# Token loads on two partition sets and two queues, and batch 1's middle Fourier stages as three products of halves

**Trace summary.** One profiled execution on the slowest core, in us unless ns is written; L12 is line 12 of the kernel. 1 busy time (PEld: TensorE's weight loads), 2 busy tenths in 40 slices (PEclk: granted clock), 3 DMA queues, 4 the chain that ended last, 5 costly groups with the idle time before them and its releaser, 6 DMA issues.

```text
span 1233.5 us, 13676 instructions
## 1 busy us (share of the span) xinstructions
PE 1207.0 (98%) x5358; PEld 984.1 (80%) x5358; DVE 692.3 (56%) x1155; ACT 317.8 (26%) x518; POOL 24.3 (2%) x28
## 2 busy tenths in 40 slices
PE   6889999999999999999999999999999999999998
PEld 2348888888888877888888988888888888889887
DVE  0456566546546656666654654654654654664665
ACT  3633322212212333232221221221221221221221
POOL 0310000000000000000000000000000000000000
PEclk9989999999999999999999999999999999999999
DMA  9978100000200142031200100000100000000000
GB/s 243 381 213 286 55 1 20 18 1 8 83 1 1 42 120 77 1 111 52 47 18 1 23 16 1 20 18 1 23 18 1 6 29 1 1 15 4 1 18 15
DMA packets 33631, 61.24 MB, mean 50 GB/s; under 512 B 2720, under 2 KB 22144, under 8 KB 32192
## 3 DMA queue, kind: packets, MB, share of 16 engines
q1 hardware_dynamic: 31616, 53.95, 14.7%
q0 software_dynamic: 1664, 6.16, 1.2%
q10 hardware_dynamic: 288, 0.27, 0.1%
HBM read 41.63 MB, written 18.74 MB: 49 GB/s over the span
## 4 chain that ended last, share of the span: by engine, by line
PE 94%; DMA 4%; ACT 1%; SPq 0%; DVE 0%; issue 0%; POOL 0%; ACTq 0%; DVEq 0%; POOLq 0%
PE pre L800 17%; PE pre L801 17%; PE pre L802 17%; PE acc L800 12%; PE acc L802 12%; PE acc L801 12%; PE fft L775 3%; DMA x_fg<-x_dram 2%; PE fft L763 1%; PE fft L747 1%; ACT pre L513 1%; DMA b_main<-a_scratch 1%; DMA a_scratch<-a_fg 0%; DMA d_in<-c_scratch 0%; ACT b_main L520 0%; SPq L348 0%
## 5 line engine op out<-in xcount | busy, mean ns | idle before, releaser
L681 DVE TENSOR_TENSOR gated<-sig,pre 128x512 f32<-128x512 f32 (+1 forms) x336 | 227.3, 677 | 413.5 <-PE pre L802 257.7
L559 ACT ACTIVATE sig<-pre 128x512 f32<-128x512 f32 (+1 forms) x336 | 198.3, 590 | 797.5 <-PE pre L802 788.4
L688 DVE TENSOR_TENSOR gl<-gated,gh 128x512 fp32r<-128x512 f32 (+1 forms) x336 | 229.0, 682 | 11.6
L800 PE MATMUL pre<-xh,w1h 128*128 128x512 f32 (+1 forms) x528 | 204.2, 387 | 2.4 <-DVE xl L661 1.4
L801 PE MATMUL pre<-xl,w1h 128*128 128x512 f32 (+1 forms) x528 | 203.9, 386 | 0.0
L802 PE MATMUL pre<-xh,w1l 128*128 128x512 f32 (+1 forms) x528 | 203.8, 386 | 0.0
L686 DVE CAST gh<-gated 128x512 fp32r<-128x512 f32 (+1 forms) x336 | 141.8, 422 | 35.8 <-DVE gated L681 1.8
L800 PE MATMUL acc<-gh,w2h 128*128 128x512 f32 (+1 forms) x384 | 150.5, 392 | 0.0
L802 PE MATMUL acc<-gh,w2l 128*128 128x512 f32 (+1 forms) x384 | 148.0, 385 | 0.0
L800 PE MATMUL pre<-yh,w2h 128*128 128x512 f32 (+1 forms) x384 | 148.0, 385 | 0.0
L801 PE MATMUL acc<-gl,w2h 128*128 128x512 f32 (+1 forms) x384 | 147.9, 385 | 0.0
(11 more groups left out here) (76 smaller groups left out, 903.2 us busy)
## 6 DMA issues: line engine op xcount, KB each, us to landing
x_fg<-x_dram SPq DMA_DIRECT2D x8, 768.0 KB, 16.1
filt_bg<-filt_dram SPq DMA_DIRECT2D x12, 512.0 KB, 3.9
out_dram<-y_sb POOLq DMA_DIRECT2D x10, 512.0 KB, 3.1
w_raw<-w_dram SPq DMA_DIRECT2D x4, 1024.0 KB, 7.8
d_in<-c_scratch SPq DMA_DIRECT2D x12, 288.0 KB, 4.0
a_scratch<-a_fg SPq DMA_DIRECT2D x16, 192.0 KB, 12.0
filt_fg<-filt_dram SPq DMA_DIRECT2D x3, 1024.0 KB, 12.9
w_raw<-w_dram SPq DMA_DIRECT2D x6, 512.0 KB, 6.2
```

The source lines that it names most:

```text
L559: nc.scalar.activation(sig[:, n % 2, 0:w], pre[:, bank, 0:w], ACT.Sigmoid, scale=scale).then_inc(sig_ready, 1)
L681: nc.vector.tensor_tensor(gated[:, n % 2, 0:w], sig[:, n % 2, 0:w], pre[:, other, 0:w], ALU.mult).then_inc(gated_ready, 1)
L688: nc.vector.tensor_tensor(gl[:, n % RING, 0:w], gated[:, n % 2, 0:w], gh[:, n % RING, 0:w].bitcast(F32), ALU.subtract).then_inc(split_read ...
L800: nc.tensor.matmul(dst, wh, h, start=start, stop=False)
```

**Timings so far.**

- median of the runs: 1234.74 us
- the profiled execution: 1235.3 us
- its span: 1233.5 us
- TensorE (PE) busy: 1207.0 us, 98%
- VectorE (DVE) busy: 692.3 us, 56%
- ScalarE (ACT) busy: 317.8 us, 26%
- PE busy in 0 to 80 us, by stretches of 20 us: 13.43, 16.25, 15.09, 16.73 us
- PE busy from 100 to 1200 us: all of it
- granted clock in 0 to 40, 40 to 60, 60 to 80, 80 to 100 us: 1.00, 0.91, 0.98, 0.85
- PE's wait for d_in, ahead of the first stage D: 2.08 us, until 77.14 us
- PE's wait for the second part of w1l: 0.96 us, until 90.62 us
- DMA traffic: 61.24 MB, of them 27.70 MB in the first 100 us

**Task.**

```python
batch, seq, dim = 2, 3008, 256            # x; layer 1: 256 -> 1536 -> 256; layer 2: 256 -> 2048 -> 256
y = np.fft.irfft(np.fft.rfft(x, axis=1) * (filt_r + 1j * filt_i), n=seq, axis=1).reshape(6016, 256)
y = (1 / (1 + exp(-(y @ w_gate))) * (y @ w_val)) @ w_out
h = y @ w_in
out = (h * (1 / (1 + exp(-1.702 * h)))) @ w_out2
```

**Change tried.** Tokens: the odd pieces of the load go to partitions 32 to 127 instead of 0 to 95, on the scalar engine's queue; the even ones stay on the sync engine's queue. Stage A multiplies the odd pieces by a matrix rolled by 32 rows, and VectorE zeroes the 32 rows above them. The last early store of batch 0's spectrum and the first load of `d_in` are split between the two queues. Two matmuls whose output isn't used stand before the first stage D. In the first tile the next part of the layer 1 weights is split ahead of the chunk's gating, not after it. Batch 1's stages B and C become three fp32r products each, with the matrices and the data split by ScalarE (high) and VectorE (low); their places move by one chunk, and the final C of each half by two. `gated` shares the memory of `sig`. The buffers that this needs are placed anew. The diff, cut to its core:

```diff
--- before.py
+++ after.py
@@ places of the middle stages of batch 1
-    if phase in ((1, 4), (1, 5)) and f % 2 == 0:
+    if phase in ((1, 4), (1, 5)) and f % 2 == 1:
         return BC_CHUNKS + 6 * (phase[1] - 4) + f // 2
...
+def b_split_place(phase, f):
+
+    return b_place(phase, f + 1)
+
+
+def prod_split_place(phase, f):
+
     if phase in ((1, 4), (1, 5)) and f % 2 == 0 and f > 0:
-        return BC_CHUNKS + 6 * (phase[1] - 4) + f // 2 - 1
+        return b_place(phase, f - 1)
     if phase in ((2, 3), (2, 4)) and f == 1:
-        return BC_CHUNKS + 6 * (phase[1] - 3) + 5
+        return c_place(phase, 3)
...
+SHIFT = P - 2 * ROWS
...
-    return np.concatenate([mat_a, mat_b, mat_c, mat_d], axis=1).astype(np.float32)
+    return np.concatenate([mat_a, mat_b, mat_c, mat_d, np.roll(mat_a, SHIFT, axis=0)], axis=1).astype(np.float32)
@@ buffers
-        sig, gated = at("sig", [2, TT]), at("gated", [2, TT])
+        sig = at("sig", [2, TT])
+        gated = sig
...
+        mat_a, mat_a_low = mats[0:2 * ROWS, 0, 0:2 * SLOTS], mat_low[:, 0:2 * SLOTS]
@@ sync engine's queue
-                for r in range(2):
+                for r in range(2 if k1 < K2 else 1):
                     sp.dma_start(c_dram[0, 0:EARLY, r * K2 + k0:r * K2 + k1, :],
...
-                for h in range(2):
+                for h in range(2 if t else 1):
                     sp.dma_start(d_in[h * SLOTS:(h + 1) * SLOTS, 0:n, :],
...
-            for p in range(X_PIECES):
+            for p in range(0, X_PIECES, 2):
                 load_x(p)
@@ scalar engine
+            def load_x(p):
+                n = NH // X_PIECES
+                act.dma_start(x_fg[SHIFT:P, p * n:(p + 1) * n, :, :],
+                              x_rows[p, :, :, :, :]).then_inc(x_loaded[p], 16)
+
+            load_x(1)
+            act.dma_start(mat_low[:, :], mats_in[:, 4 * P:5 * P]).then_inc(mats_loaded, 16)
             act.dma_start(sign[:, :], sign_in).then_inc(sign_loaded, 16)
+            for p in range(3, X_PIECES, 2):
+                load_x(p)
...
+            def high_of_mats():
+                nc.scalar.copy(mat_bh[:, :], mat_b).then_inc(mat_high, 1)
+                nc.scalar.copy(mat_ch[:, :], mat_c).then_inc(mat_high, 1)
+
+            def high_of_b(j):
+                act.wait_ge(bb_loaded[j % 2], 16 * ((j - BC_CHUNKS) // 2 + 1))
+                act.wait_ge(b_done, j)
+                nc.scalar.copy(bh_bg[:, :, :], b_bg[:, j % 2, :, :]).then_inc(bh_ready, 1)
+
+            def high_of_prod(j):
+                act.wait_ge(sum_bg_ready, j + 1 - BC_CHUNKS)
+                nc.scalar.copy(prodh_bg[:, :, :], prod_bg[:, :, :]).then_inc(prodh_ready, 1)
...
+            k0 = C_PIECES[-1][0]
+            act.wait_ge(c_evac, BC_CHUNKS)
+            act.dma_start(c_dram[0, 0:EARLY, K2 + k0:2 * K2, :],
+                          spectrum(k0, K2)[M1:M1 + EARLY, :, :]).then_inc(c0_stored, 16)
+            act.wait_ge(c0_stored, 32 * len(C_PIECES))
+            n = len(pairs_of(0))
+            act.dma_start(d_in[SLOTS:2 * SLOTS, 0:n, :],
+                          c_dram[0, :, :, :].rearrange("(i h) s c -> h s i c", h=2)[1, :, 0:n, :]
+                          ).then_inc(d_loaded, 16)
...
                 if n >= 2:
-                    act.wait_ge(gated_ready, n - 1)
+                    act.wait_ge(split_ready, n - 1)
...
+                    if phase == (1, 0) and f % 2 == 0 and f // 2 + 1 < W1_UNITS:
+                        high_of_w1(f // 2 + 1)
                     gate(phase, f)
@@ vector engine
+            def low_of_b(j):
+                dve.wait_ge(bh_ready, j + 1 - BC_CHUNKS)
+                nc.vector.tensor_tensor(bl_bg[:, j % 2, :, :], b_bg[:, j % 2, :, :], bh_bg[:, :, :].bitcast(F32),
+                                        ALU.subtract).then_inc(bl_ready, 1)
+
+            def low_of_prod(j):
+                dve.wait_ge(prodh_ready, j + 1 - BC_CHUNKS)
+                nc.vector.tensor_tensor(prodl_bg[:, :, :], prod_bg[:, :, :], prodh_bg[:, :, :].bitcast(F32),
+                                        ALU.subtract).then_inc(prod_ready, 1)
...
+            for p in range(1, X_PIECES, 2):
+                nc.vector.memset(x_fg[0:SHIFT, p * n:(p + 1) * n, :, :], 0.0).then_inc(zeroed, 1)
...
-                    gated_chunk(phase, f)
                     if phase == (1, 0) and f % 2 == 0 and f // 2 + 1 < W1_UNITS:
                         low_of_w1(f // 2 + 1)
+                    gated_chunk(phase, f)
@@ tensor engine
+                mat, rows = (mat_a_low, P) if piece % 2 else (mat_a, 2 * ROWS)
+                nc.tensor.matmul(pair(a_bank(a)[0:2 * SLOTS, :]), mat, x_fg[0:rows, i:i + 2, a // A_CHUNKS, :],
...
-                nc.tensor.matmul(b_bank(j), mat_b, flat(b_in(j)), start=True, stop=True).then_inc(b_done, 1)
+                    products(b_bank(j), mat_bh[:, :], mat_bl[:, :], flat(bh_bg[:, :, :]),
+                             flat(bl_bg[:, j % 2, :, :]), True, True).then_inc(b_done, 1)
...
+                    products(c_bank(j), mat_ch[:, :], mat_cl[:, :], flat(prodh_bg[:, :, :]),
+                             flat(prodl_bg[:, :, :]), True, True).then_inc(c_done, 1)
...
-            pe.wait_ge(mats_loaded, 16)
+            pe.wait_ge(mats_loaded, 32)
...
+            for _ in range(2):
+                nc.tensor.matmul(acc[:, 0, :], mat_b, flat(mats[:, 0:4, :]), start=True, stop=True)
             for k in range(KD):
                 stage_d(0, k)
```

More of the change, by code:

```diff
@@ L104, in c_place @@
 def c_place(phase, f):
+    if phase in ((1, 4), (1, 5)) and f % 2 == 1 and f > 1:
+        return BC_CHUNKS + 6 * (phase[1] - 4) + f // 2 - 1
+    if phase in ((2, 3), (2, 4)) and f == 3:
+        return BC_CHUNKS + 6 * (phase[1] - 3) + 5
+    return None
+def b_split_place(phase, f):
+    return b_place(phase, f + 1)
+def prod_split_place(phase, f):
     if phase in ((1, 4), (1, 5)) and f % 2 == 0 and f > 0:
-        return BC_CHUNKS + 6 * (phase[1] - 4) + f // 2 - 1
+        return b_place(phase, f - 1)
     if phase in ((2, 3), (2, 4)) and f == 1:
-        return BC_CHUNKS + 6 * (phase[1] - 3) + 5
+        return c_place(phase, 3)
     return None
@@ L189, in spectral_mlp @@
         align()
+        mats_place = place[0]
         mats = at("mats", [4, P])
@@ L209, in spectral_mlp @@
         c_bg = at("c_bg", [2, DIM])
-        d_in = at("d_in", [7, DIM])
+        bh_bg = at("bh_bg", [2, DIM], F32R)
+        mat_ch = at("mat_ch", [P], F32R)
+        align()
+        d_place_at = bg_place + 22 * 1024
+        assert place[0] <= d_place_at
+        place[0] = d_place_at
+        d_in = at("d_in", [7, DIM])
+        place[0] = mats_place
+        mat_bh, mat_bl = at("mat_bh", [P], F32R), at("mat_bl", [P], F32R)
+        mat_cl = at("mat_cl", [P], F32R)
+        place[0] = bg_place
+        align()
+        assert place[0] == bg_place
+        place[0] += 8 * 1024
+        bl_bg = at("bl_bg", [2, 2, DIM], F32R)
+        prodh_bg = at("prodh_bg", [2, DIM], F32R)
+        prodl_bg = at("prodl_bg", [2, DIM], F32R)
         place[0] = w1_place
@@ L225, in spectral_mlp @@
         b_tail = at("b_tail", [K2 - MAIN, DIM])
-        place[0] = bg_place
+        mat_low = at("mat_low", [P])
+        b_place_at = place[0]
         b_main = at("b_main", [MAIN, DIM])
-        place[0] = bg_place
+        assert place[0] <= d_place_at
+        place[0] = b_place_at
         idle_fg = at("idle_fg", [TT])
@@ L233, in spectral_mlp @@
         pre, acc, fft = psum("pre", 4), psum("acc", 2), psum("fft", 2)
-        mat_a = mats[0:2 * ROWS, 0, 0:2 * SLOTS]
+        mat_a, mat_a_low = mats[0:2 * ROWS, 0, 0:2 * SLOTS], mat_low[:, 0:2 * SLOTS]
         mat_b, mat_c = mats[:, 1, :], mats[:, 2, :]
@@ L317, in spectral_mlp @@
         sign_ready = sem("sign_ready")
+        mat_high, mat_split = sem("mat_high"), sem("mat_split")
+        bh_ready, bl_ready = sem("bh_ready"), sem("bl_ready")
+        sum_bg_ready, prodh_ready = sem("sum_bg_ready"), sem("prodh_ready")
         b_done, swap_ready, direct_ready = sem("b_done"), sem("swap_ready"), sem("direct_ready")
@@ L491, in _ @@
         def _(act):
-            act.dma_start(mats[:, :, :], mats_in.rearrange("p (m n) -> p m n", m=4)).then_inc(mats_loaded, 16)
+            act.dma_start(mats[:, :, :], mats_in[:, 0:4 * P].rearrange("p (m n) -> p m n", m=4)
+                          ).then_inc(mats_loaded, 16)
+            def load_x(p):
[4 more added lines that the diff above has]
+            act.dma_start(mat_low[:, :], mats_in[:, 4 * P:5 * P]).then_inc(mats_loaded, 16)
             act.dma_start(sign[:, :], sign_in).then_inc(sign_loaded, 16)
+            for p in range(3, X_PIECES, 2):
+                load_x(p)
             act.wait_ge(sign_loaded, 16)
@@ L507, in swap_halves @@
                 if j > BC_CHUNKS:
-                    act.wait_ge(prod_ready, j - BC_CHUNKS)
+                    act.wait_ge(c_done, j)
                 if j == 0:
@@ L591, in _ @@
                             high_of_y(0)
```

(43 more changed lines are left out.)

**Effect.** The edit hardly moved the run time (-0.25%).

| | before | after |
|---|---|---|
| median of 13 runs each | 1234.39 us (1233.14 to 1235.78) | 1231.62 us (1230.25 to 1234.08) |
| ratio | | 0.9975, 95% interval 0.9967 to 0.9983 |
| the profiled execution, its span | 1235.3, 1233.5 us | 1230.69, 1228.9 us |
| stage A's first matmul | 7.17 us | 17.75 us |
| stage A's last result of batch 0 out of PSUM | 32.21 us | 34.85 us |

The change saves 2.8 us, not 13. The last three rows say where: up to the first product of layer 1 nothing was saved at all; 3.1 us were saved from there to the first product into `acc`, and 1.5 us in all the rest. (The three parts add up to the 4.6 us between the two spans.

A forecast was written before the change was run, and what follows sets the result against it. TensorE hardly rests from about 87 us; before that, the transfer chain bounds. Savings of 7 + 0.7 + 1.3 + 0.8 + 4.2 = 14 us, less half a microsecond for new waits, gave 1221.2 us, range 1216.5 to 1228.

The forecast's parts named there:

- At some 400 GB/s the 6.3 MB would take 16 us: Token loads ahead of stage A: off 96 partitions at 243 GB/s, they would near the 412 GB/s of later transfers.
- this rival: Token loads: two partition sets in flight don't add up, rate stays near 243 GB/s, nothing saved there, 1228 us; one in five.
- I count 7 us saved: Token loads and stage A: with faster loads, stage A limits at 8 x 1.97 us after a later start; 7 us saved.
- the forecast's slow case: Whole kernel: loads keep their rate, later start costs 3 us, twelve middle steps each wait 1 us for splits; 1238 us.
- A start 3 us later: Stage A's start: 3 us later, because its rolled matrix queues behind a token piece.
- The second queue for the last store and for half of `d_in` (stage D's input), 0.7 us: Transfers between the early spectrum and stage D: splitting the last store and `d_in` saves two issues, 0.7 us.
- Two idle matmuls before stage D keep the clock up, 1.3 us: In the wait for `d_in`: they may keep TensorE's clock up, sparing products at 0.43 us instead of 0.24; 1.3 us.
- Splitting the next weights before gating, 0.8 us: Layer 1 weights in the first tile: splitting them before gating takes 0.8 us off a wait.
- Three products in place of a full fp32 stage, 4.2 us: Batch 1's stages B and C: three products cost TensorE 0.68 us against 0.86; 24 stages save 4.2 us.
- for small new waits: Whole kernel: half a microsecond taken off the summed savings for small waits that the change adds.
- Gated over its sigmoid costs nothing: Shared memory of `gated` and `sig`: costs nothing while the split follows at once.

**Why the prediction was wrong, and what was right.**

The forecast was 1221.2 us, 13 us faster, with a range up to 1228; measured were 1231.62 us, 2.8 us faster. **The main cause: moving half of the token pieces to other partitions and another queue cost 2.9 us where it was to save 7.** With the token loads alone put back as they were, the changed kernel took 1228.75 us, and these 9.9 us are most of the 10.4 between forecast and measurement.

*"At some 400 GB/s the 6.3 MB would take 16 us": this step failed.* It took the 412 GB/s of other transfers as the rate that the tokens would reach once both partition sets were in use. Those transfers were stores from SBUF (the on-chip memory) to DRAM and filter loads; for the first 3.8 us stores alone, at 418 GB/s. The two sets moved 257 GB/s between 10 and 20 us on two queues, 269 on one queue, and one set moved 262 in the changed kernel: no gain from the second set, however it is queued. Single transfers that span all 128 partitions moved the same bytes at 399 and 403 GB/s, with rows of 8 or 6 KB, and in the kernel before brought layer 1's first product from 82.1 to 74 us and the time to 1227.92 us, or 1226.89 us in one run, though with stage A working on other data. So the premise, that 96 partitions are slow to load, was right, and worth 7 us; the remedy didn't meet it.

What makes one wide transfer fast and two narrower ones not is left open: over both sets the bytes fall evenly on the two halves of the partitions, so the even spread alone can't be it. The Trainium skill (SBUF — State Buffer, "Can I just issue two DMAs to hit both halves?") states just this: 6% more from two transfers, since they share the same DMA engines, and only one transfer over all 128 partitions reaches every port. The changed kernel's trace agrees: from 8 to 12 us, with both sets on the way, it moved 275 GB/s, and from 20 to 26 us, with one set alone, 261, 5% less. (In the variant with only ScalarE's order changed, 283 and 249.) The prediction named this rival, with 1228 us and one chance in five. That was too little: the only evidence for its own rate came from other transfers, and the 3 us of a late start were left out of the rival's time.

*"I count 7 us saved": the sum doesn't give it.* Stage A began at 7.17 us before. Three microseconds later and eight pieces of 1.97 us make 25.9 us, where the last piece was done at 31.6: 5.7 us. In the same way the terms of the forecast's slow case (loads as slow as before, 3 us, twelve waits of 1 us, the other gains kept) make 1243 us and not 1238. Neither changes the verdict.

*"A start 3 us later": the term was mis-sized.* Stage A started at 17.75 us, 10.6 us later than before. The rolled matrix stood in its queue behind a piece of 768 KB, and when its turn came, its packets of 512 bytes took turns with 8 KB packets of the other queue: from 13 to 17.7 us that queue moved 149 packets with 0.06 MB, the other one 150 with 1.10 MB. TensorE sat idle for 11.4 us, and then started at half its clock: the granted clock was 0.50 (1.2 GHz) from 10 to 20 us, and its first four instructions took 3.73 us, where four take 1.88 at full clock. With the matrix moved ahead of the piece the kernel took 1229.23 us; the matrix landed at 12.0 us, and then the wait was for the second piece, until 18.0 us. Of the lateness 2.6 us were left when stage A's last result was out, and 1.4 us when it was stored (3.5 us for the store in place of 4.8). At stage D 0.7 us were left, and stage D ran 0.7 us shorter, so that layer 1 started at 82.11 us in both.

*The second queue for the last store and for half of `d_in` (stage D's input), 0.7 us: nothing came of it.* From the last spectrum result out of PSUM (TensorE's output memory) to `d_in` landed it took 6.57 us before, and 6.66 us after. The store was there 0.3 us sooner. But from the issue of `d_in` to its landing it took 4.88 us in place of 4.51, though its two issues now run side by side.

*Two idle matmuls before stage D keep the clock up, 1.3 us: not shown.* No run takes them away alone. Stage D took 2.89 us in all five profiles with them; in the three without them it took 3.58, 5.36 and, with the tokens on 128 partitions in rows of 8 KB, 2.94 us. Behind stage D the kernel before ran nine slowed products, seven of them at 0.43 us, which cost 1.8 us. The changed kernel's profile has none. But with the same idle matmuls in place, the variants with the matrix ahead, with the swap of the halves ahead and with the tokens as before each have nine too (1.6 us), and the one with all tokens on one queue seven (1.4 us). Stage D and these products together lost 2.4 us or more without the idle matmuls and, but for the changed kernel's own profile, 1.4 to 1.6 us with them, which makes some 0.8 us as an estimate. The changed kernel's profiled execution was thus a lucky one: it is 0.9 us faster than its median, and that of before 0.9 us slower than its own, which is the gap between the 4.6 us of the spans and the 2.8 us of the medians.

*Splitting the next weights before gating, 0.8 us: right, and a little more.* The wait of 0.96 us is gone. Of the 3.1 us saved between layer 1's first product and the first one into `acc`, 1.8 us are the clock, and 1.3 us this wait with the slow restart behind it.

*Three products in place of a full fp32 stage, 4.2 us: right in price, but 2.5 us and more were given back.* Three starts lie 0.68 us apart in all, where a stage took 0.86 us. From the first product into `acc` to the end the changed kernel was 1.5 us faster. The prediction looked at VectorE's load and found slack. It overlooked an order: at the second chunk of a tile ScalarE empties `acc` before it swaps the halves of stage B's result, and so waited 4.1 us for products that lie behind stage B on TensorE. Before, with stage B at the first chunk, the swap came ahead of that. In tiles 4 and 5 the whole chain ran late, by 0.98 and 1.53 us for TensorE. With the swap put ahead, both waits went, this stretch was 4.6 us faster than before, and the kernel took 1228.68 us. The half microsecond that the prediction took off "for small new waits" was mis-sized for want of this one.

*Gated over its sigmoid costs nothing: as far as the profile shows.* ScalarE waits 43.1 us in all until VectorE has split the gated product, whose memory the next sigmoid takes, but TensorE waits for neither.

The parts fit together: the changed kernel with the tokens loaded as before is 5.8 us faster than before. In its profile 3.1 us are saved ahead of layer 1's first product, 1.5 us from there to the first product into `acc` (1.3 us of them at the weights), and 1.5 us behind. The token part takes 2.9 us back. Of the first 3.1 us, 0.7 us are stage D; 1.6 us come from token loads that ended at 27.9 us and not at 29.6, with the same code for them; the rest wasn't followed. Why the loads ended earlier is open. The medians differ by nearly as much as the spans, so it is hardly one execution's luck. It may be where the arrays lie in DRAM, which wasn't tried.

**What to carry to other kernels.**

A load that leaves a quarter of the partitions out isn't mended by a second load to other partitions; lay the data out so that each transfer spans all 128. Before a rate is taken from other transfers, look at their direction: here stores stood for loads. A small operand of short rows that travels beside bulk loads is late even at the head of its own queue (12.0 us here); holding the bulk loads back for it, or sending it together with the matrices of 2 KB rows that landed at 7.1 us, wasn't tried. Pieces that are used in order are best kept on one queue, though here only the trace and no time shows it. When an operation moves by one place in one engine's order, go through every other engine's order at the new place: the cost was not more work but a wait for something younger.

**What the runs showed of the hardware.**

- Token loads of 96 partitions moved 243 to 269 GB/s from 10 to 20 us, with the DMA engines' time all but used up, loads of 128 partitions 399 to 403 GB/s. Stores from 96 partitions didn't suffer so: from 30 to 33.8 us of the kernel before they alone moved 418 GB/s.
- In the stretches looked at, two busy queues moved as many packets as each other, whatever their size. With token packets of 8 KB on both, from 8 to 12 us, each had half of the engines' time; with packets of 512 bytes and less on one of them, from 13 to 17.7 us, it was 149 packets with 0.06 MB to 150 with 1.10 MB.
- A matrix of 64 KB took 16.0 us from issue to landing behind a piece of 768 KB on its own queue, and 10.7 us without it (behind the matrices of 256 KB alone), with the other queue's bulk loads under way.
- TensorE's clock fell to 0.50 during its 11.4 us of idling, where it had stayed at 1.00 with waits of 1.3 us between bursts.
- Seven to twelve slowed products after stage D came in seven of the eight profiles (with and without idle matmuls ahead of stage D), and none in the changed kernel's own.
